# Other rooms and another order for slot weights, zero products in TensorE's waits, and copies moved to ScalarE

**Trace summary.** The page is one execution under the profiler, slowest core; times in us unless marked ns, Lnnn a source line. Parts: engine busy times, 40 slices in busy tenths (PEclk is TensorE's granted clock), DMA queues, the critical chain, the costliest instruction groups (busy, mean ns, idle before and its releaser), DMA issues. The chain is left out here.

```text
span 843.3 us, 25471 instructions
## 1 busy us (share of the span) xinstructions
PE 790.8 (94%) x7467; PEld 583.1 (69%) x7468; DVE 637.3 (76%) x1628; ACT 480.8 (57%) x1060; POOL 354.7 (42%) x396
## 2 busy tenths in 40 slices
PE   4999987867969999999999999999999999999994
PEld 3555552734447888777777777777777777777773
DVE  6787776598958888877777777777777777777772
ACT  2566565133635555556666666666666666666662
POOL 7000001001033333345666666666666566666642
PEclk9999997765879999999999999999999999999998
DMA  9999969945022333334444445444444444444441
GB/s 246 271 293 327 336 187 257 279 120 160 11 72 80 88 98 84 92 106 116 108 114 108 112 108 117 109 110 111 112 107 114 116 108 112 107 116 105 118 110 19
DMA packets 98723, 115.21 MB, mean 137 GB/s; under 512 B 13088, under 2 KB 71824, under 8 KB 98544
## 3 DMA queue, kind: packets, MB, share of 16 engines
q1 hardware_dynamic: 80512, 97.59, 40.8%
q0 software_dynamic: 17536, 16.91, 12.1%
q10 hardware_dynamic: 624, 0.04, 0.0%
HBM read 39.74 MB, written 27.77 MB: 80 GB/s over the span
## 5 line engine op out<-in xcount | busy, mean ns | idle before, releaser
L1785 PE MATMUL ps<-w2hl,x_ring 128*128 x1848 | 339.3, 326 | 0.0
L841 ACT ACTIVATE x_ring<-ps 128x512 f16<-128x512 f32 x462 | 250.7, 595 | 107.8 <-PE ps L1764 104.9
L1386 DVE SCALAR_TENSOR_TENSOR x_ring<-ps,x_ring 128x512 f16<-128x512 f32 x462 | 297.2, 685 | 17.5 <-ACT x_ring L841 13.7
L637 POOL DMA_INDIRECT stage<-pay_rows,row_id x146 | 142.6, 976 | 247.1 <-PE ps L1764 189.5
L1785 PEld LDWEIGHTS ps<-w2hl,x_ring 128*128 128x128 f16 x1848 | 171.0, 98 | 90.9 <-issue 1.0
L651 POOL DMA_INDIRECT out_rows<-x_ring,row_out x146 | 182.5, 1250 | 58.3 <-issue 42.5
L1789 PE MATMUL ps<-w2hl,x_ring 128*128 x1848 | 190.6, 246 | 1.0 <-DVE x_ring L1386 1.0
L1789 PEld LDWEIGHTS ps<-w2hl,x_ring 128*128 128x128 f16 x1848 | 159.7, 98 | 31.5 <-DVE x_ring L1386 1.6
L1764 PE MATMUL ps<-c,x_ring 96*128 96x128 f16 x1848 | 142.4, 220 | 0.5 <-DVE c L1379 0.5
L847 ACT ACTIVATE x_ring<-ps,scl 128x192 f32<-128x192 f32 x146 | 61.4, 420 | 116.0 <-PE ps L1789 116.0
L1764 PEld LDWEIGHTS ps<-c,x_ring 96*128 96x128 f16 x1848 | 120.6, 98 | 0.9 <-issue 0.7
(11 more groups left out here) (352 smaller groups left out, 704.3 us busy)
## 6 DMA issues: line engine op xcount, KB each, us to landing
x_ring<-a_room SPq DMA_DIRECT2D x231, 192.0 KB
out_rows<-zero SPq DMA_DIRECT2D x14, 768.0 KB, 8.4
stage<-in_moe_w SPq DMA_DIRECT2D x13, 768.0 KB, 8.0
x_ring<-in_x SPq DMA_DIRECT2D x6, 1536.0 KB, 11.7
a_room<-in_moe_w SPq DMA_DIRECT2D x8, 768.0 KB, 9.3
x_ring<-in_moe_w SPq DMA_DIRECT2D x5, 768.0 KB, 12.7
stage<-pay_rows,row_id POOLq DMA_INDIRECT x146, 2.8
out_rows<-x_ring,row_out POOLq DMA_INDIRECT x146, 2.3
```

Of the source, the lines that this page charges most:

```text
L637: g.indirect_dma_start(crow[:, n % CR, :], None, pay[:, :], bass.IndirectOffsetOnAxis(ap=row_id[:, n:n + 1], axis=0)).then_inc(g_in[n % CR ...
L841: a.activation(hh[:, m % 2, 4 * half:4 * half + 4, :].rearrange("p j q -> p (j q)"), ps[:, 2 + 2 * (m % 2) + half, :], ACT.Relu).then_inc( ...
L1386: last = v.scalar_tensor_tensor(hl[:, m % 2, 4 * half:4 * half + 4, :].rearrange("p j q -> p (j q)"), ps[:, 2 + 2 * (m % 2) + half, :], 0. ...
L1785: t_.matmul(ps[:, 6 + b % 2, 0:2 * D], hh[:, m % 2, j, :], w, start=k == 0 and j == 0, stop=False)
```

**Timings so far.**

| what | value |
|---|---|
| time, median of 3 runs | 845.34 us (844.66 to 845.76) |
| profiled execution: its own time | 845.18 us |
| profiled execution: span in the trace | 843.3 us |
| mean granted TensorE clock, whole span | 0.953 of full speed |
| granted clock 160 to 175 us | 0.50 to 0.55 |
| granted clock 185 to 215 us | 0.50 |
| granted clock 300 us to the end | 0.99 |
| busy: TensorE, VectorE, ScalarE | 790.8, 637.3, 480.8 us |
| size of one load of slot weights | 768 KB |

**Reference program.**

```python
def _moe_ref(x, phi, w1, w2):            # soft mixture
    logits = x @ phi                     # 32 slots
    d = softmax of logits over the rows
    slot_input = (d.T @ x).reshape(E, S_per_e, D)
    for e in range(E):
        h = np.maximum(slot_input[e] @ w1[e], 0.0)
        slot_out[e] = h @ w2[e]
    c = softmax of logits over the slots
    return c @ slot_out.reshape(n_slots, D)

def _moe2_ref(x, w_gate, w_noise, noise, w1, w2):   # best two of 8
    logits = x @ w_gate
    noise_scale = np.log1p(np.exp(x @ w_noise))
    noisy_logits = logits + noise_scale * noise
    # the best two per row, their softmax as weights top2_w, then
    # out[row] += top2_w * (np.maximum(x[row] @ w1[e], 0.0) @ w2[e])
```

**Modification.**

- Loads: the first slot weights of expert 7 get a room of their own (`x0`), so their load no longer waits for experts 0 and 1. Second slot weights 4 to 7, the hidden rows and the third layer's first weights move to other rooms; the loads are issued, and the second slot weights used, in another order (`W2_ORDER`).
- The transposes `quads`, their copies and their inputs come after the first slot products, none between them.
- `keep_clock(n, bank)` puts n products of zeros by zeros (128 rows, 384 columns) into TensorE's stream at 7 places: 82 products in all.
- ScalarE makes all seven copies of the gate logits (before: two), both absolute values (before: one) and `1 + exp(-|z|)` (before: VectorE). VectorE adds `max(z, 0)` while the logarithm is made, and one pass over the noisy logits falls away.

```diff
+    W2_ORDER = (0, 1, 4, 5, 2, 6, 3, 7)
-        w1_rooms = [r1, r2, x1, x2, gr2, cv1, gr1, r1]
-        w1_again_rooms = [r1, stage2[:, 0:2 * F], a3_f[:, 0:2 * F], a3_f[:, 2 * F:4 * F], r2, x1, cv1, x2]
+        w1_rooms = [r1, r2, x1, x2, gr2, cv1, gr1, x0]
+        w1_again_rooms = [cv1, stage2[:, 0:2 * F], r1, r2, a3_f[:, 0:2 * F], a3_f[:, 2 * F:4 * F], x1, x2]
-        w2_rooms = t2_rooms + [r2[:, 0:W2N], x1[:, 2 * F - W2N:2 * F], gr2[:, 0:W2N], cv1[:, 0:W2N]]
+        w2_rooms = t2_rooms + [r1[:, 0:W2N], r2[:, 0:W2N], x1[:, 2 * F - W2N:2 * F], gr2[:, 0:W2N]]
...
             load_w1(3)
             load_w1(5)
+            load_w1(7)
+            sp.wait_ge(w2_lo, 5)
+            load_w2(0)
             sp.wait_ge(lg_ps, STEPS)
             load_w1(6)
-            for e in range(3):
-                sp.wait_ge(w2_lo, 5 + e)
-                load_w2(e)
+            sp.wait_ge(w2_lo, 6)
+            load_w2(1)
             sp.wait_ge(w1s_used, 2)
-            load_w1(7)
             load_w2(4)
+            load_w2(5)
+            sp.wait_ge(w2_lo, 7)
+            load_w2(2)
+            sp.wait_ge(w1s_used, 4)
+            load_w2(6)
             sp.wait_ge(w2_lo, 8)
             load_w2(3)
-            sp.wait_ge(w1s_used, 4)
-            load_w2(5)
             sp.wait_ge(w1s_used, 6)
-            load_w2(6)
             load_w2(7)
...
+            def gl_out(q):
+                act.wait_ge(gl_ps, q + 1)
+                a.activation(gl[...q...], ps[:, 6 + q % 2, 0:32 * E], ACT.Copy).then_inc(gl_evac, 1)
             for i, (lo, hi) in enumerate(GATE_PARTS):
...
+                for q in (range(3), (5, 6))[i]:
+                    gl_out(q)
+                act.wait_ge(gl_evac, (3, QGROUPS)[i])
+                a.activation(ga[:, lo:hi, :], gl[:, lo:hi, E:2 * E], ACT.Abs).then_inc(z_abs, 1)
+                if i == 0:
+                    gl_out(3)
                 act.wait_ge(z_abs, i + 1)
                 a.activation(ga[:, lo:hi, :], ga[:, lo:hi, :], ACT.Exp, scale=-1.0).then_inc(z_exp, 1)
+                act.wait_ge(z_exp, i + 1)
+                a.activation(gb[:, lo:hi, :], ga[:, lo:hi, :], ACT.Identity, bias=1.0).then_inc(z_w, 1)
+                if i == 0:
+                    gl_out(4)
                 act.wait_ge(z_w, i + 1)
                 a.activation(gc[:, lo:hi, :], gb[:, lo:hi, :], ACT.Ln).then_inc(z_ln, 1)
...
             def w_part(i):
-                dve.wait_ge(z_exp, i + 1)
-                v.tensor_scalar(gb[:, at, :], ga[:, at, :], 1.0, None, ALU.add).then_inc(z_w, 1)
                 dve.wait_ge(z_w, i + 1)
                 step(v.scalar_tensor_tensor(ga[:, at, :], gb[:, at, :], -1.0, ga[:, at, :], ALU.add, ALU.subtract))
+                step(v.scalar_tensor_tensor(ga[:, at, :], gl[:, at, E:2 * E], 0.0, ga[:, at, :], ALU.max, ALU.subtract))
             def noisy(i):
-                step(v.tensor_tensor(gc[:, at, :], gc[:, at, :], ga[:, at, :], ALU.subtract))
-                step(v.scalar_tensor_tensor(gc[:, at, :], gl[:, at, E:2 * E], 0.0, gc[:, at, :], ALU.max, ALU.add))
+                step(v.tensor_tensor(gc[:, at, :], gc[:, at, :], ga[:, at, :], ALU.add))
...
+            def keep_clock(n, bank):
+                for _ in range(n):
+                    t_.matmul(ps[:, bank, 0:2 * D], zero16[:, 0:P], zero16[:, 0:2 * D], start=True, stop=True,
+                              skip_group_check=True)
+            keep_clock(3, 1)      # ahead of the slot outputs' transposes
+            keep_clock(3, 1)      # ahead of the gate matrix
+            keep_clock(4, 1)      # ahead of the gate logits
+                keep_clock(2, 1)  # behind each of the 7 groups of gate logits
+            keep_clock(10, 4)     # behind the slot matrices
+            keep_clock(14, 4)     # behind the largest sum's spread, ahead of the counts
+            keep_clock(34, 1)     # behind the lookups, ahead of the main loop
```

More of the change, by code:

```diff
@@ L70, in soft_then_top2_moe @@
     QGROUPS = T // 16
-    QUADS_H = 3
     GATE_PARTS = ((0, 3 * 16), (3 * 16, T))
@@ L201, in soft_then_top2_moe @@
         cut = [3 * 4 * P]
+        so_rows = carve(D)
+        cut = [2 * F]
         h_t = carve(FJ * E * (NS + SL)).rearrange("p (j x) -> p j x", j=FJ)
-        so_rows = carve(D)
-        cut = [4 * F]
-        h_rows = carve(BANK)
+        h_rows = stage1[:, FJ * D:FJ * D + BANK]
         a_halves = cT_room.bitcast(F16).rearrange("p (i k f) -> p i k f", i=E // 2, k=2)
@@ L254, in soft_then_top2_moe @@
         r1, r2 = stage1[:, 0:2 * F], stage1[:, 2 * F:4 * F]
-        x1, x2 = ring[:, 4 * F:6 * F], ring[:, 2 * F:4 * F]
+        x0, x1, x2 = ring[:, 0:2 * F], ring[:, 4 * F:6 * F], ring[:, 2 * F:4 * F]
         gr1, gr2 = gate_room[:, 0:2 * F], gate_room[:, 2 * F:4 * F]
@@ L319, in soft_then_top2_moe @@
         ctT_ps, ctT_ready, gl_ps, gl_evac = sem("ctT_ps"), sem("ctT_ready"), sem("gl_ps"), sem("gl_evac")
-        gl_late, codes_ready = sem("gl_late"), sem("codes_ready")
+        codes_ready = sem("codes_ready")
         z_abs, z_exp, z_w, z_ln, m_diff, m_exp = (sem(n) for n in ("z_abs", "z_exp", "z_w", "z_ln", "m_diff", "m_exp"))
@@ L487, in _ @@
             load_w1(5)
+            load_w1(7)
+            sp.wait_ge(w2_lo, 5)
+            load_w2(0)
             sp.wait_ge(lg_ps, STEPS)
             load_w1(6)
-            for e in range(3):
-                sp.wait_ge(w2_lo, 5 + e)
-                load_w2(e)
+            sp.wait_ge(w2_lo, 6)
+            load_w2(1)
             sp.wait_ge(w1s_used, 2)
-            load_w1(7)
             load_w2(4)
+            load_w2(5)
[3 more added lines that the diff above has]
+            load_w2(6)
             sp.wait_ge(w2_lo, 8)
             load_w2(3)
-            sp.wait_ge(w1s_used, 4)
-            load_w2(5)
             sp.wait_ge(w1s_used, 6)
-            load_w2(6)
             load_w2(7)
             for e in range(E):
-                if e == 0:
-                    sp.wait_ge(w1s_used, E)
-                elif e == 1:
+                if e == 1:
                     sp.wait_ge(so_ps, 2)
                 elif e == 2:
+                    sp.wait_ge(so_ps, 3)
+                elif e == 3:
                     sp.wait_ge(so_ps, 4)
                 elif e == 4:
-                    sp.wait_ge(so_ps, 5)
-                elif e == 5:
-                    sp.wait_ge(so_ps, 6)
+                    sp.wait_ge(so_ps, 7)
                 elif e == 6:
@@ L782, in _ @@
                          ).then_inc(h_zero, 1)
-            for q in range(2, 5):
-                c_rows_dense(q)
             act.wait_ge(w1s_used, E)
@@ L790, in _ @@
                              ps[:, 0, part * BANK // 2:(part + 1) * BANK // 2], ACT.Relu).then_inc(hr_ready, 1)
-            for q in range(5, QGROUPS):
+            for q in range(2, QGROUPS):
                 c_rows_dense(q)
+            def gl_out(q):
+                act.wait_ge(gl_ps, q + 1)
+                a.activation(gl[:, 16 * q:16 * (q + 1), :].rearrange("p t e -> p (t e)"),
+                             ps[:, 6 + q % 2, 0:32 * E], ACT.Copy).then_inc(gl_evac, 1)
             for i, (lo, hi) in enumerate(GATE_PARTS):
[L797 to L804, removed]
+                for q in (range(3), (5, 6))[i]:
[4 more added lines that the diff above has]
+                    gl_out(3)
                 act.wait_ge(z_abs, i + 1)
                 a.activation(ga[:, lo:hi, :], ga[:, lo:hi, :], ACT.Exp, scale=-1.0).then_inc(z_exp, 1)
+                act.wait_ge(z_exp, i + 1)
+                a.activation(gb[:, lo:hi, :], ga[:, lo:hi, :], ACT.Identity, bias=1.0).then_inc(z_w, 1)
+                if i == 0:
+                    gl_out(4)
                 act.wait_ge(z_w, i + 1)
@@ L1061, in turned_c @@
                 v.tensor_copy(cT(q), ps[:, 4 + q % 2, :]).then_inc(ctT_ready, 1)
-            for q in range(QUADS_H):
-                turned_c(q)
+            turned_c(0)
             dve.wait_ge(h_zero, 1)
@@ L1073, in _ @@
                 last.then_inc(ht_ready, 1)
-            for q in range(QUADS_H, QGROUPS):
+            for q in range(1, QGROUPS):
                 turned_c(q)
@@ L1119, in a_low @@
                                        ALU.mult, ALU.subtract).then_inc(a_lo, 1)
[L1121 to L1130, removed]
             def small(s, i):
@@ L1165, in top @@
                     step(v.scalar_tensor_tensor(gc[:, at, :], gb_s, -BIG, gc[:, at, :], ALU.mult, ALU.add))
[L1166 to L1170, removed]
             w_part(0)
-            gl_out(4)
             dve.wait_ge(nz_ready, 2)
@@ L1179, in _ @@
             top(0, 1)
-            dve.wait_ge(gl_late, 2)
             noisy(1)
@@ L1599, in _ @@
             for e in range(0, E, 2):
[L1600 to L1607, removed]
                 for n in (e, e + 1):
@@ L1617, in _ @@
                 mm.then_inc(w1s_used, 2)
-            quads(QUADS_H)
+            quads(0)
             for j in range(FJ // 2):
@@ L1622, in _ @@
             mm.then_inc(ht_ps, 1)
```

(19 more changed lines are left out.)

**Predicted.** Between 120 and 245 us a relay from slot weights through gate logits and VectorE's selection to ranks and tables bounds the kernel. 6 + 1.5 + 1.5 - 0.5 + 2 + 2 = 12.5 us, less one, gives 834 us, range 827 to 843.

**After the run.** Run time went down by 0.52%.

| | median us | lowest to highest | ratio to before (95% interval) |
|---|---|---|---|
| before, 7 runs | 844.66 | 843.80 to 845.96 | |
| changed, 7 runs | 839.49 | 837.35 to 846.47 | 0.9948 (0.9930 to 0.9967) |
| changed, 12 more runs | 840.52 | 837.51 to 845.94 | 0.9948 (0.9930 to 0.9966) |

The ratio of the 12 more runs is to 23 runs of the kernel before beside them (median 844.46 us). The change is faster by about 4.4 us (0.0052 of 844.66), not by 11. The spread grew as well: 8 to 9 us in each row of the changed kernel, against 2.2 us here and at most 5.1 us in any later series of the kernel before (841.66 to 846.80).

A forecast was written before the change was run, and what follows sets the result against it.

The forecast's parts named there:

- the loads: Slot-weight loads before the gate logits: two go into the DMA engines' idle stretch, the rest end earlier, 6 us gained.
- the rank products: Products from 190.8 to 202.6 us, before at half speed with VectorE setting part of their pace: 2 us gained.
- the main loop's start: First passes: eight products took 2.76 us, later 1.46; 34 zero products in the 5.93 us wait before bring 2 us.
- waits that reappear: Between 120 and 245 us: one us taken off the 12.5 us sum for waits that come back.
- end near 149 to 150 us: Second-layer weight loads: seven of 768 KB remain behind about 131 us, 2.4 us each at 326 GB/s; 6 us gained.
- shift alike: The eight loads of the next weights queue behind the slot-weight loads and move earlier by the same 6 us.
- The clock in the gate logits: First 24 gate-logit products, before 5.32 us at half speed: at full speed some 1.5 us less before the logarithm.
- ScalarE's chain: Middle stage: ScalarE's longer chain gives 0.5 us back.
- VectorE's shorter work: VectorE from 169.5 to 189.8 us loses the 0.43 us addition, and one pass moves into a wait: 1.5 us gained.
- busy without a break: Claim that VectorE had no waits from 169.5 to 189.8 us, within its 1.5 us gain.
- The strongest way to slower: Zeros don't hold the clock: 6 us lost before the main loop, 4 at gate logits; 851 us; slower 0.09.

The follow-up runs named there:

- changed, second trace: The changed kernel run again as it is, nothing changed against it: median 840.52 us, ratio 0.9948 over 12 runs.

**Why the prediction had the direction right and the size wrong.**

The forecast was 11 us faster, 834 us in a range of 827 to 843 us, as the sum of six terms. Measured were 4.4 us by ratio; the change was faster, but by less than half of what was said.

**Main cause.** The kernel gained 4.4 us instead of 11 because the loads brought less than half of their 6 us, and because what VectorE gained was then spent waiting for other weights, 3.17 us in the first trace. The forecast added the gains of loads, clock and VectorE as if one path held them all. The stage has two chains that join where VectorE takes the largest sum of the folded matrix: the gate logits with VectorE's selection, and the landing of the third layer's weights with TensorE's products and ScalarE's sums of them, which before the change had only 2.8 us to spare. Start times in five traces, in us:

| | ScalarE's last sum ends | VectorE takes the largest sum | main loop's first eight products | span |
|---|---|---|---|---|
| kernel before | 183.27 | 186.03, no wait | 245.95 | 843.3 |
| changed, first trace | 184.21 | 184.32, after 3.17 of waiting | 243.77 | 839.5 |
| changed, second trace | 184.57 | 187.67, no wait | 246.40 | 842.1 |
| changed, 14 more zeros | 180.69 | 180.80, after 0.26 of waiting | 238.45 | 834.3 |
| the same, last four loads halved | 174.77 | 181.77, no wait | 241.00 | 836.9 |

The first trace of the changed kernel gives the account of the miss. Up to the largest sum the forecast had 6 us from the loads, 1.5 from the clock, 1.5 from VectorE and 0.5 against, 8.5 in all; VectorE came 4.9 us earlier: the loads had brought 2.4 us instead of 6, the rest was as forecast. Then it waited 3.17 us for the other chain, which left 1.7 us. Of 2 us for the rank products 0.15 came, of 2 us for the main loop's start nearly all: 3.8 us. So of the 12.5 us that were added up, 3.6 failed in the loads, 3.2 in this wait, for which the forecast had only one us "for waits that reappear", and 1.9 in the rank products.

That wait appears only in executions in which the clock is back in time for the gate logits. In the first trace the clock was 1.00 in them; in the second it was 0.50 from 157 to 178 us, and VectorE came 1.6 us later than before and waited for nothing. With 14 more zeros in TensorE's wait for the last second slot weights the ratio fell from 0.9948 (0.9930 to 0.9966) to 0.9925 (0.9911 to 0.9940); with half of the last four weight loads left out besides, to 0.9889 (0.9875 to 0.9903), which is 9.4 us. Without any zeros the same halved loads changed nothing (0.9988 both). So the landing costs time where the clock is held and none where it isn't. How long the wait is differs: 3.17 us where the loads took 3.5 us each and TensorE made its last products at half clock, 0.26 us in the only trace with the 14 more zeros and whole loads.

**The loads (6 us forecast).** The step that failed was that the loads "end near 149 to 150 us". That was set against 156.29 us, where TensorE took the last second slot weights. The median of the 16 DMA engines did finish them at 149.93 us, but the slowest at 152.67 us (before: 154.14 and 156.25). So 3.6 us came. At the gate logits' start 2.4 were left: the clock was 0.50 from 153 to 156 us, and from the last second slot products to the first gate product it took 5.25 us, 4.07 before and, with the clock held by 14 more zeros, 4.07 again. In time, the new loads are worth 1 to 2 us (841.41 us with the old loads, 839.49 and 840.52 with the new). A fetch is over when its slowest engine is.

**The next weights "shift alike".** That the third layer's loads would come 6 us earlier too failed as well. They landed at 179.69 us instead of 180.47 in the first trace, at 177.73 us in the second and at 176.84 us with the 14 more zeros: 0.8 to 3.6 us. The forecast never asked when they were needed; in the first trace ScalarE's sums of them ended 0.9 us later than before.

**The clock in the gate logits (1.5 us), ScalarE's chain (0.5 us against).** At full clock the way from the first gate product to the noisy logits took 8.2 us, against 9.2 before: the sum of 1.0 us is right. At half clock it took 13.2 us with zeros and 11.2 without. The forecast treated the clock as a certainty or a rival; it differed from execution to execution. ScalarE's part costs 2 us where the clock is low.

**VectorE's shorter work (1.5 us).** The number is right: from the first pass over the noisy logits to the largest sum VectorE needs 15.0 us instead of 16.5. Its parts are not all the forecast's. VectorE was not "busy without a break" there: it waited 0.49 us for ScalarE, and a third of the gain is this wait gone, which is luck; the addition and one pass give the other 1 us.

**The rank products (2 us).** The forecast had them at full clock. Nearly nothing came in the first trace: the clock was 0.51 from 190 to 200 us, 0.50 before, in spite of the 14 zeros ahead. From the largest sum to the last table of row numbers it took 52.5 us, 52.65 before. With the old loads and the zeros the clock happened to be 0.94 from 190 to 200 us, and the same stretch took 51.1 us: 1.5 us is what a higher clock gave there. Over all traces the stretch took 50.8 to 53.3 us with the 14 zeros and 51.2 to 52.85 without, so this term too changes from execution to execution. Whether the 14 zeros pay is open: with halved loads the ratio was 0.9921 with them and 0.9970 without, and no trace shows why.

**The main loop's start (2 us).** Right: with the 34 zeros alone the kernel took 841.48 us, without any 843.58; the first eight products took 1.47 us instead of 2.76, and they began 0.3 to 0.4 us sooner behind the last table.

**The strongest way to slower** (zeros that don't hold the clock, 851 us) was real in part: the gate logits ran at half clock and their zeros cost 2 us up to the noisy logits. But the 34 zeros ran at full clock (5.68 us), which TensorE had from the lookups ahead of them, so the 6 us of loss forecast there never came, and the execution had a span of 842.1 us, below the 843.3 of before. Two of the 19 runs of the changed kernel took longer than the kernel before's median, 845.94 and 846.47 us; they have no trace.

**What to carry to other kernels.**

Before gains of several parts are added, follow each to where the chains join and write down the slack of the other chain at that point; here only 2.8 us were to spare, and 3 us of gain ended in a wait. Work put into waits to hold the clock should leave no long wait uncovered: with one gap of 2.6 to 2.75 us ahead of the filled ones the clock was full in one execution's gate logits and half in the other's, and the spread was 9 us. A filled DMA queue is to be judged by its slowest engine, and two traces of the same program are worth more than one when the clock is part of the argument.

**What the hardware showed that was not expected.**

- In one execution of the changed kernel TensorE was busy 21.00 of 21.00 us from 157 to 178 us and the granted clock was 0.50 all the while.
- With 14 products of zeros by zeros, 2.45 us, in a wait of 3.1 us the clock was 1.00 before, in and behind it; with none in a wait of 2.58 or 2.75 us it fell. In another execution it fell behind a wait of 1.60 us.
- One load of 96 partitions took 3.1 to 3.6 us, one of the same 768 KB to 128 partitions 2.4 us, with the DMA engines full in both; the windows show 215 to 258 GB/s against 326.
- Of the 16 engines of a load the slowest ended 0.4 us behind the first in one case (the load that landed at 135.56 us) and 3.2 us in another (at 152.67 us), both in the first trace of the changed kernel. Why, the runs don't tell.
